# First keys issued by ScalarE's queue, router weights by SyncE's, a split wait for the constants, and the last pair's addition on VectorE

## The edit

The first keys are issued by ACT at the head of its queue, with beta and tau behind them under a semaphore of their own. The router weights, the skip weights and the embeddings are issued by SP behind the third pair's queries and keys. POOL raises `consts_made` a first time after the masks of the attention. The sum of the last pair is taken by DVE; PE waits for `consts_made` a second time before the router.

```diff
+        wr_cleared = sem("wr_cleared")
+        beta_loaded = sem("beta_loaded")
-        SMALL = 4 + KC
+        SMALL = 2 + KC
+        def load_two_heads(queue, p, t, src, signal):
+            for h in range(2):
+                queue.dma_start(raw[p % 2][t][:, 0:NT - 1, h * D:(h + 1) * D],
+                                src[p, h, 0:FULL].rearrange("(i p) d -> p i d", p=P)).then_inc(signal, 16)
+            queue.dma_start(raw[p % 2][t][0:ST, NT - 1, :].rearrange("p (h d) -> p h d", h=2),
+                            src[p, :, FULL:S].rearrange("h s d -> s h d")).then_inc(signal, 16)
 # SP
-            load_qk(0)
+            load_heads(0, 0, q_v, qk_loaded[0])
             load_qk(1)
             load_v(0)
 ...
             sp.wait_ge(turned, 3)
             load_qk(2)
+            sp.wait_ge(wr_cleared, 1)
+            sp.dma_start(wr[:, :, 0:E], moe_w_gate...).then_inc(small_loads, 16)
+            for c in range(KC):
+                sp.dma_start(wr[:, c, E:E + 1], moe_w_skip...).then_inc(small_loads, 16)
+            sp.dma_start(emb[:, :], moe2_expert_emb).then_inc(small_loads, 16)
 # POOL
                 link(pool.tensor_copy(causal_last[half, :], causal[half, half]))
+            pool.sem_inc(consts_made, 1)
 ...
             link(pool.memset(wr[:, :, EW:P // KC], 0.0))
+            pool.sem_inc(wr_cleared, 1)
 ...
-            add_pair(NP - 1)
+            pool.wait_ge(added, NP)
 # ACT
-            act.dma_start(betab[:, :], beta.partition_broadcast(P)).then_inc(small_loads, 16)
-            act.dma_start(taub[:, 0:1], moe2_tau.partition_broadcast(P)).then_inc(small_loads, 16)
-            (the six loads of wr and emb)
+            load_two_heads(act, 0, 1, k_v, qk_loaded[0])
+            act.dma_start(betab[:, :], beta.partition_broadcast(P)).then_inc(beta_loaded, 16)
+            act.dma_start(taub[:, 0:1], moe2_tau.partition_broadcast(P)).then_inc(beta_loaded, 16)
             keep_q(0)
-            act.wait_ge(small_loads, 16 * SMALL)
+            act.wait_ge(beta_loaded, 32)
 # DVE, behind the attention's loop
+            dve.wait_ge(added, NP - 1)
+            dve.wait_ge(mem_kept, 2 * NP)
+            dve.wait_ge(loc_kept, 2 * NP)
+            nc.vector.tensor_tensor(x[:, (B - 1) * NT:B * NT, C - 2 * D:C]..., t_loc, t_mem, ALU.add).then_inc(added, 1)
 # PE, before the first router
             pe.wait_ge(added, NP)
+            pe.wait_ge(consts_made, 2)
             pe.wait_ge(small_loads, 16 * SMALL)
```

More of the change, by code:

```diff
@@ L426, in load_heads @@
             def load_heads(p, t, src, signal):
[L427 to L431, removed]
+                load_two_heads(sp, p, t, src, signal)
             def load_qk(p):
@@ L456, in _ @@
             load_qk(2)
+            sp.wait_ge(wr_cleared, 1)
+            sp.dma_start(wr[:, :, 0:E], moe_w_gate.rearrange("(c p) e -> p c e", p=P)).then_inc(small_loads, 16)
+            for c in range(KC):
+                sp.dma_start(wr[:, c, E:E + 1], moe_w_skip[c * P:(c + 1) * P].unsqueeze(1)).then_inc(small_loads, 16)
+            sp.dma_start(emb[:, :], moe2_expert_emb).then_inc(small_loads, 16)
             def store_pairs(p):
@@ L908, in _ @@
                     make_phi(p + 1)
+            dve.wait_ge(added, NP - 1)
+            dve.wait_ge(mem_kept, 2 * NP)
+            dve.wait_ge(loc_kept, 2 * NP)
+            nc.vector.tensor_tensor(x[:, (B - 1) * NT:B * NT, C - 2 * D:C].rearrange("p i (h d) -> p i h d", h=2),
+                                    t_loc, t_mem, ALU.add).then_inc(added, 1)
             chain2 = [0]
```

## The computation

```python
# q, k, v: (B=4, H=8, S=576, D=64); M_prev (B,H,D,D); z_prev (B,H,D); beta (H)
local = softmax(causal(q @ k.T / sqrt(D))) @ v
q_p   = where(q > 0, q, exp(q) - 1) + 1
mem   = (q_p @ M_prev) / (q_p @ z_prev + 1e-6)
g     = 1 / (1 + exp(-beta))
x     = (g * mem + (1 - g) * local)            # to rows: (2304, 512)

# first layer: rows with x @ w_skip > 0 only, 8 experts, F = 1024
e     = argmax(x @ w_gate);  p = softmax(x @ w_gate)[e]
x     = x + p * (relu(x @ w1[e]) @ w2[e])      # other rows stay x

# second layer: all rows, 8 experts
logit = cos(x, expert_emb) / tau
e     = argmax(logit);  p = softmax(logit)[e]
out   = p * (relu(x @ w1[e]) @ w2[e])
```

## Baseline

| what | value |
|---|---|
| time, median of 3 runs | 785.96 us (785.14 to 788.0) |
| time of the profiled execution | 782.88 us |
| span of the profiled execution | 781.1 us |
| PE busy | 688.8 us, 88% |
| PE weight load busy | 492.2 us, 63% |
| DVE, ACT, POOL busy | 256.3, 260.1, 145.3 us |
| chain that ended last | PE 78%, DMA 9%, issue 3%, DVE 3%, ACT 3%, POOL 1% |
| mean granted clock of PE | 0.938 of full speed |

### Its profile

One profiled execution on the slowest core, in us unless ns is written; L12 is line 12 of the kernel. 1 busy time (PEld: TensorE's weight loads), 2 busy tenths in 40 slices (PEclk: granted clock), 3 DMA queues, 4 the chain that ended last, 5 costly groups with the idle time before them and its releaser, 6 DMA issues.

```text
span 781.1 us, 13817 instructions
## 1 busy us (share of the span) xinstructions
PE 688.8 (88%) x5014; PEld 492.2 (63%) x5015; DVE 256.3 (33%) x699; ACT 260.1 (33%) x711; POOL 145.3 (19%) x145
## 2 busy tenths in 40 slices
PE   5999999999998738988960599999999999999993
PEld 3666666676666425655640477677677687686781
DVE  4667667667674751222324300000000010000000
ACT  3766666666762532332330011111111111111110
POOL 3121221222211031322220011111111111111111
PEclk9999999999998857999985599999999999999998
DMA  5455565655313301899556001110088800011000
GB/s 125 107 143 151 154 172 148 172 155 149 103 48 130 117 4 57 314 391 382 193 222 200 34 27 40 40 36 21 26 284 324 308 31 24 30 40 33 28 27 13
DMA packets 103433, 97.75 MB, mean 125 GB/s; under 512 B 71576, under 2 KB 76248, under 8 KB 103392
## 3 DMA queue, kind: packets, MB, share of 16 engines
q1 hardware_dynamic: 96640, 86.62, 34.1%
q0 software_dynamic: 5344, 10.55, 4.3%
q10 hardware_dynamic: 1408, 0.04, 0.1%
HBM read 89.78 MB, written 11.90 MB: 130 GB/s over the span
## 4 chain that ended last, share of the span: by engine, by line
PE 78%; DMA 9%; issue 3%; DVE 3%; ACT 3%; POOL 1%; SPq 1%; DVEq 0%; POOLq 0%; ACTq 0%
PE out_ps L1359 19%; PE pS L1346 15%; PE out_ps L1197 7%; PE ring L1170 6%; PE pS L1136 6%; PE ring L1346 5%; DMA probs<-x_mid,next_ids 4%; PE out_ps L1390 3%; PE pS L1156 2%; PE ring L1208 2%; DMA x_mid<-pT,this_ids 2%; PE ring L1317 2%; PE ring L1117 2%; ACT ring L708 1%; PE ring L1252 1%
## 5 line engine op out<-in xcount | busy, mean ns | idle before, releaser
L1359 PE MATMUL out_ps<-w,probs 128*128 128x512 f32 x352 | 154.7, 592 | 0.0
L1346 PEld LDWEIGHTS pS<-probs,w 128*128 128x128 f32 x1056 | 122.7, 194 | 11.6 <-issue 10.0
L1346 PE MATMUL pS<-probs,w 128*128 128x128 f32 x1056 | 123.0, 277 | 1.2 <-ACT probs L736 1.2
L1359 PEld LDWEIGHTS out_ps<-w,probs 128*128 128x128 f32 x352 | 65.2, 190 | 73.7 <-issue 73.7
L772 ACT ACTIVATE probs<-pS 128x256 f32<-128x256 f32 x66 | 25.3, 384 | 235.2 <-PE pS L1346 235.2
L667 ACT COPY pT<-ring 128x384 f32<-128x384 f32 (+2 forms) x128 | 58.1, 494 | 71.3 <-PE ring L1170 70.5
L1093 DVE TENSOR_SCALAR pT<-out_ps,this_gate 128x512 f32<-128x512 f32 x22 | 16.5, 750 | 190.3 <-PE out_ps L1359 190.3
L691 ACT ACTIVATE probs<-pS,nmax 128x128 f32<-128x128 f32 (+3 forms) x128 | 66.3, 533 | 3.8 <-DVE nmax L888 2.7
L587 POOL DMA_INDIRECT probs<-x_mid,next_ids x34 | 34.9, 1026 | 173.4 <-PE ring L1317 143.6
L888 DVE TENSOR_REDUCE nmax<-pS 128x2 f32<-128x256 f32 (+1 forms) x64 | 51.3, 822 | 45.0 <-PE pS L1144 34.9
L1197 PE MATMUL out_ps<-pT,w 128*64 128x128 f32 (+3 forms) x896 | 60.6, 271 | 0.8 <-DVE w L879 0.8
(11 more groups left out here) (211 smaller groups left out, 772.8 us busy)
## 6 DMA issues: line engine op xcount, KB each, us to landing
w<-in_moe_w_dram SPq DMA_DIRECT2D x128, 512.0 KB, 7.4
w<-in_q_dram SPq DMA_DIRECT2D x32, 128.0 KB, 2.5
w<-in_k_dram SPq DMA_DIRECT2D x32, 128.0 KB, 2.4
w<-in_v_dram SPq DMA_DIRECT2D x32, 128.0 KB, 2.5
x_mid<-x SPq DMA_DIRECT2D x8, 512.0 KB, 3.3
probs<-x_mid,next_ids POOLq DMA_INDIRECT x34, 3.3
w<-in_q_dram SPq DMA_DIRECT2D x16, 32.0 KB, 2.4
w<-in_k_dram SPq DMA_DIRECT2D x16, 32.0 KB, 2.4
```

Source lines behind the costliest of these rows:

```text
L1346: last = nc.tensor.matmul(h_ps[f // 2][:, f % 2 * U:(f % 2 + 1) * U], w1_sb[n][:, c, f * P:(f + 1) * P], xT[:, c, :], start=c == 0, stop=c ...
L1359: last = nc.tensor.matmul(y_ps[:, :], hT[:, f, :], w2_sb[n][:, f, :], start=f == 0, stop=f == FC - 1)
```

## On the chip

New time over old: 0.996, so close to no change.

The changed kernel takes 783.28 us (median of 22 runs, 779.99 to 787.89) against 785.88 us for the kernel before (22 runs). The ratio is 0.996 with a 95% interval of 0.9944 to 0.9977. That is 3.1 us less (785.88 x 0.004), between 1.8 and 4.4 us. The profiled executions took 781.07 us (span 779.3) and 782.88 us (span 781.1), 1.8 us apart. Of the executions timed later, one of the kernel before was slow (795.01 us) and is left out of every comparison.

What follows compares the result with a forecast made beforehand. The prediction took PE as the limit between two places where it stands still: 1.4 us won at the start and 0.8 us at the attention's end sum to 2.2 us, 785.96 - 2.2 = 783.8 us, range 781.2 to 786.4.

Steps and rivals of the forecast that it cites:

- What is won at the start should be carried through: Between the two changed places PE is the limit, busy 59.48 of 60 us mid-attention, so the start's gain should last.
- 1.4 us at the start: PE's first transposes: pair 0's keys issued 1.8 us sooner on ACT's queue; 1.4 us taken, PE starting near 6.0 us.
- PE would need the early signal: PE's start: with the keys sooner, PE would wait for POOL's tables without the early signal; no size given.
- 0.8 us at the attention's end: After DVE's last scaling: POOL's 1.54 us addition becomes about 0.8 us on DVE, the 0.13 us handover mostly goes; 0.8 us won.
- The sum of 2.2 us: Whole kernel: the gains at the start and the attention's end together, 785.96 - 2.2 = 783.8 us, 0.3% faster.
- The way to slower: Second layer's 361 us: granted clock 0.93 instead of 0.94 adds 3.6 us, giving 787.4 us; slower by over 0.5%: 0.06.

## Afterwards

### Why the prediction was right, and what it left out

The main cause of the gain of 3.1 us is that two stretches in which PE stood still became shorter, and that behind the second one PE then spent less time at half clock (the half-clock stretch was 3.4 instead of 6.8 us). In the profiled executions the parts are: PE's first transpose at 6.01 instead of 7.39 us (1.38 us), the stretch between DVE's last scaling and the router 1.00 instead of 1.71 us (0.71 us), and the router's first groups in 6.65 instead of 7.71 us (1.06 us). The two executions are 3.08 us apart at that point, and the measured ratio of 0.996 says 3.1 us. That the two agree so closely is partly luck: the interval of the ratio reaches from 1.8 to 4.4 us, the same two executions end only 1.8 us apart, and the kernel before does not always start at 7.39 us, as the table shows.

All eight profiled executions, in us. "Scaling" is the end of DVE's last scaling, "router's first" PE's first transpose of the router (of x in the last line), "third group" the start of the third group of transposes of x, "second router" the start of DVE's work on the second layer's logits. "Keys on ACT" is the changed start; "late signal" is the changed kernel in which PE waits for POOL's last table, "pair 1 held" the one in which pair 1's loads wait for pair 0's; the last three lines are the kernel before with the old start and the sum on DVE:

```
                         PE     scaling  router's  third   second    first unit,  span
                         start  ends     first     group   router    2nd layer
before                   7.39   243.82   245.53    253.24  418.83    465.77       781.1
keys on ACT, sum POOL    6.17   242.59   244.31    251.81  418.32    466.32       781.6
changed kernel           6.01   242.51   243.51    250.16  416.06    463.96       779.3
 with the late signal    6.53   242.99   243.99    250.57  417.06    464.54       779.9
 with pair 1 held        5.78   242.16   243.16    249.88  422.00    469.27       784.6
sum on DVE alone         8.33   244.60   245.60    252.32  420.23    467.78       783.1
 sum done twice          8.29   245.14   247.00    255.12  426.14    474.01       789.3
 embeddings first        8.31   244.72   245.73    251.93  417.37    465.45       780.8
```

Point by point:

- "What is won at the start should be carried through" held. From PE's start to DVE's last scaling it takes 236.3 to 236.9 us in all eight, so the moved router weights and the shorter wait of ACT cost nothing there. At the other end, from the second layer's first result to the end of the span, it takes 315.3 to 315.4 us in all eight.
- "1.4 us at the start" was the right size for the profiled pair, 1.38 us. The keys were issued 1.8 us sooner and PE started 3.35 us after their issue instead of 2.95 us. The reason for giving less than the 1.8 us of sooner issue is only half settled: with pair 1's loads held back PE started at 5.78 us, 0.2 us sooner. But the figure took the 7.39 us of one execution as the kernel's own. Three executions with the same first loads started PE at 8.29 to 8.33 us, which would make the gain about 2.2 us.
- That PE would need the early signal held: with POOL's last table as the condition PE started at 6.53 us, 0.5 us later.
- "0.8 us at the attention's end" held in kind and was 0.1 us too high: the addition took 0.84 us, as forecast, but a handover of about 0.13 us within DVE took the place of POOL's.
- The sum of 2.2 us was low because it had no term for PE's clock behind the idle stretch, though that stretch lay open in the trace of before: the granted clock stays at 0.50 for 6.8 us there. With idle stretches of 2.64, 2.64 and 2.79 us the half-clock stretch was 6.8 us, with 1.93 us (four executions) and 1.49 us it was 3.4 us. The kernel with the sum done twice on DVE, 2.79 us idle and 6.8 us at half clock, shows that it is not POOL's work. It is not the length of the idle stretch alone either: in the first layer of the same traces idle stretches of 2.2 to 4.6 us are followed by 3.4 us at half clock each time, with PE at work again when the clock fell or 0.2 us later. What separates all these cases is how long PE stayed idle after the fall: 0.34 to 1.59 us in the three long ones, at most 0.30 us in the others. The missing term is 1.0 us in the profiled pair.
- That this term is no accident of one pair is borne out by the timed executions. Twice the span times what the mean granted clock lacks of 1 is an execution's whole time at half clock. It averages 100.8 us in 69 executions of the three kernels with the long idle stretch and 97.7 us in 46 executions of the three with the short one: 3.1 us less, with a 95% interval of 1.6 to 4.5. If all of it fell on work it would be worth half, an estimate of 0.8 to 2.3 us. The averages cover the whole kernel, so other stages, and the end at which PE is idle, add to their scatter.
- The way to slower was wrong in its mechanism. It had the second layer's clock fall at random times. The second layer past its first result is the same to 0.1 us in all eight executions, and its mean of 0.94 to 0.95 comes mostly from the sorting ahead of it and the first unit, at 0.50 until 452 us, and for the rest from the last 7 to 10 us, when PE has no more work. What scatters is the first layer: from the third group to the second router it took 165.4 to 172.1 us. That is where the execution with pair 1 held back lost its 6 us, and such scatter hides changes of one part in the times. What it comes from was not tested.

Why the two profiled executions end only 1.8 us apart, though 3.08 us apart in the router: 0.3 us went back by the second router (418.83 against 416.06, 2.77 apart), and 0.96 us more by the first unit of the second layer (1.81 apart). There the changed kernel's half-clock stretch reached 2.1 us further into that unit, from 446.7 to 451.9 us against 449.5 to 452.55, which at half clock is worth 1.1 us. In the other executions that part takes 47.3 to 48.1 us as in the changed one (47.9); the execution of before, at 46.9 us, was the short one.

The times of the separate parts do not decide: the start alone gave 0.6 us less (2.7 less to 1.3 more), the sum alone 0.7 us less (2.5 less to 1.2 more). That the gain at the attention's end reaches the end of the kernel is shown by one time: with the sum on DVE and PE's embedding transposes moved ahead of its wait, the kernel took 2.4 us less than the kernel before (1.2 to 3.7). That the gain at the start does so is argued from the stage times, in which nothing takes it back, and not shown by a time of its own.

### What to carry to other kernels

Where the engine that bounds a kernel stands idle between two stages, price the gap twice: once for its own length, and once for the work that runs at half clock behind it; the second can be larger than the first (1.06 against 0.71 us here). The gap's length does not tell the second price by itself: look at when in the gap the clock falls, and in more than one execution. When one condition of a wait is made to come sooner, look at when the next one is met; here the constants would have taken back 0.5 us of the keys' 1.4. And where time scatters by several us in a stage that the change does not touch, compare the times at which stages end, not only the totals.

### What the runs showed that was not expected

- The same first loads landed in two ways. In the execution of before the DMA engines were 0.97 busy from 2.4 to 4.4 us and moved 172 GB/s; in three executions of kernels with the same first loads they were 0.52 to 0.53 busy and moved 101 GB/s, and PE began 0.9 us later. With the keys on the second queue it was 247 to 254 GB/s each time. The first windows of the kernel before, of the one with the sum alone moved, and of the changed kernel:

```profile
2.40:4.40 2.00, 0.00 (x0) 0.00 (x0) 0.16 (x3) 0.00 (x0) 1.54 (x7) 1.00 0.97 172
```

```profile
2.40:4.40 2.00, 0.00 (x0) 0.00 (x0) 0.15 (x3) 0.00 (x0) 1.54 (x7) 1.00 0.52 101
```

```profile
2.40:4.40 2.00, 0.00 (x0) 0.00 (x0) 0.16 (x3) 0.38 (x1) 1.44 (x7) 1.00 1.20 253
```

What makes the old start slow or quick stays open. The Trainium skill, on the page "DMA: Bandwidth & Descriptors", section "Issuing engines are not separate DMA queues", says that starting transfers from several engines saves only the time of issuing them. The issue was 1.8 us sooner here and PE's start 1.4 us in the one pair, which agrees; against the three executions near 8.3 us the gain is 2.2 us, more than the issue.

- The half-clock stretch after the attention had one of two lengths in all eight executions, 3.4 or 6.8 us, and nothing between. In the first layer idle stretches of up to 2.9 us passed without any fall. It began 1.1 to 3.6 us after PE's last work of the attention (1.2 us after the embeddings' transposes where they had been moved), in some executions when PE was already at work again: PE had restarted at 245.60 us in the kernel with the sum alone moved, and its clock fell at 246.95.
